# Turning twelve tiles of softmax probabilities: 32x32 blocks on VectorE and moves by DMA instead of TensorE transposes

**Profile.** How to read it: one execution, slowest core, us unless ns; L and a number is a source line. 1 busy time by engine, 2 the same in 40 slices (tenths; PEclk the granted TensorE clock), 3 DMA queues, 4 the chain that set the end, 5 groups by cost and what they waited for, 6 DMA issues and landing times.

```text
span 1160.7 us, 18580 instructions
## 1 busy us (share of the span) xinstructions
PE 1156.2 (100%) x7523; PEld 1123.0 (97%) x7523; DVE 861.0 (74%) x1154; ACT 495.9 (43%) x836; POOL 0.7 (0%) x6
## 2 busy tenths in 40 slices
PE   9999999999999999999999999999999999999999
PEld 7999998989999999999999999999999999999999
DVE  7786789788788892367887878697346787777778
ACT  6554464445544542245434333344233533333334
POOL 0000000000000000000000000000000000000000
PEclk9999999999999999999999999999999999999999
DMA  7396894979887989938786877748894877776762
GB/s 274 147 356 242 295 348 178 355 283 353 327 319 296 374 343 327 333 143 325 307 286 228 313 254 272 261 166 278 253 361 165 338 265 263 254 267 253 265 254 90
DMA packets 73593, 319.53 MB, mean 275 GB/s; under 512 B 7388, under 2 KB 14500, under 8 KB 57124
## 3 DMA queue, kind: packets, MB, share of 16 engines
q1 hardware_dynamic: 72788, 316.90, 73.9%
q10 hardware_dynamic: 720, 1.44, 0.3%
HBM read 221.81 MB, written 96.51 MB: 274 GB/s over the span
## 4 chain that ended last, share of the span: by engine, by line
PE 98%; DMA 1%; SPq 0%; issue 0%; DVE 0%
PE ps L712 22%; PE ps L713 22%; PE ps L714 22%; PE ps L1157 20%; PE ps L1065 11%; DMA late<-in_k 1%; PE ps L740 1%; PE ps L721 1%; PE ps L729 1%; PE ps L767 0%; SPq L423 0%; PE ps L839 0%; SPq L430 0%; SPq L433 0%; SPq L436 0%
## 5 line engine op out<-in xcount | busy, mean ns | idle before, releaser
L1157 PE MATMUL ps<-hw,w2s 128*128 128x384 f32 x1320 | 231.4, 334 | 0.0
L1157 PEld LDWEIGHTS ps<-hw,w2s 128*128 128x128 f32 x1320 | 229.0, 188 | 0.0
L1288 ACT ACTIVATE ps<-ps 128x384 f32<-128x384 f32 (+1 forms) x185 | 92.1, 503 | 197.4 <-PE ps L714 187.3
L712 PE MATMUL ps<-x,wab 128*128 128x384 f32 x500 | 167.5, 335 | 0.0
L714 PE MATMUL ps<-x,wab 128*128 128x384 f32 x500 | 167.1, 334 | 0.0
L713 PE MATMUL ps<-x,wab 128*128 128x384 f32 x500 | 167.0, 334 | 0.0
L1288 ACT ACTIVATE hw<-xraw 128x768 fp32r<-128x768 f32 x112 | 94.6, 846 | 164.1 <-DVE xraw L2423 86.9
L712 PE MATMUL ps<-x,w1s 128*128 128x384 f32 x448 | 150.2, 335 | 0.0
L714 PE MATMUL ps<-x,w1s 128*128 128x384 f32 x448 | 149.7, 334 | 0.0
L713 PE MATMUL ps<-x,w1s 128*128 128x384 f32 x448 | 149.7, 334 | 0.0
L1065 PE MATMUL ps<-w,h 128*128 128x512 f32 x576 | 133.0, 391 | 0.0
(11 more groups left out here) (214 smaller groups left out, 1776.1 us busy)
## 6 DMA issues: line engine op xcount, KB each, us to landing
wab<-kept_ab SPq DMA_DIRECT2D x70, 512.0 KB, 5.7
w1s<-kept_w SPq DMA_DIRECT2D x32, 1024.0 KB, 6.3
w2s<-kept_w SPq DMA_DIRECT2D x16, 2048.0 KB, 7.6
w1s<-kept_w SPq DMA_DIRECT2D x16, 1536.0 KB, 6.2
w2s<-kept_w SPq DMA_DIRECT2D x16, 1536.0 KB, 6.2
kept_ab<-wab SPq DMA_DIRECT2D x42, 512.0 KB, 4.8
raw<-in_w SPq DMA_DIRECT2D x16, 1024.0 KB, 10.0
kept_w<-w SPq DMA_DIRECT2D x16, 1024.0 KB, 12.7
```

The costliest lines, as they stand in the source:

```text
L712: pe.matmul(dst, stat(HI), mov(HI), start=first, stop=False, skip_group_check=True)
L1157: return pe.matmul(ps[:, first_bank + s, 0:N], w2s[:, n, w_part, at:at + P], hw[:, H_PLACE[n], h_part, kt, :], start=begins, stop=ends, sk ...
L1288: return act.activation(dst, src, ACT.Copy)
```

**Starting point.**

| | before |
|---|---|
| median of 3 runs, us | 1162.32 |
| profiled execution, us (span) | 1162.55 (1160.7) |
| TensorE busy | 1156.2 us, 100% |
| VectorE busy | 861.0 us, 74% |
| ScalarE busy | 495.9 us, 43% |
| TensorE's share of the chain that ended last | 98% |
| SyncE's DMA queue, share of 16 engines | 73.9% |
| granted TensorE clock | 1.0 |

**Reference program.**

```python
def _attn_ref(q, k, v):                      # 4 batches, 8 heads, 576 tokens, 64 wide
    # chunks of 64 tokens attend to themselves alone
    scores = scale * np.matmul(q_c, k_c.transpose(0, 1, 2, 4, 3))
    scores = scores - np.max(scores, axis=-1, keepdims=True)
    attn = np.exp(scores)
    attn = attn / (np.sum(attn, axis=-1, keepdims=True) + 1e-09)
    return np.matmul(attn, v_c)

x = attention, as 2304 tokens x 512
x = (x @ w_a) * (x @ w_b) @ w_out            # d_ff 1536
for e in range(4):                           # moe2, F 1024
    h = np.maximum(x @ w1[e], 0.0)
    out += p[:, e:e + 1] * (h @ w2[e])
```

**Change tried.** For tiles 6 to 17 TensorE no longer transposes and ScalarE no longer copies the turned tile back. VectorE transposes the tile in 32x32 blocks into a second buffer (`spare`, `pb`, or the q slot), and eight DMAs of 32 partitions x 256 elements (32 KB each) on SyncE's queue put the blocks in place. Now the keys of one head lie on the partitions of one half, so v of these tiles is laid out by token, and `attend` and the copy of its result follow that order with the same number and size of matmuls. In T = 0 the moves of a pair are issued at w = 2, 4, 6 behind the stores of `kept_w1`; in T = 1 at w = 1, 3, 5, and there the loads of the next q and k come later. The sixteen moves of a pair have to land before `attend_moved`.

```diff
+        def slot_moved(t):
+            return slot_p(t).rearrange("p (i h c) -> p h i c", i=2, h=HEADS)
+        def crossed(t):
+            return slot(t, 0) if t >= 2 * TILES else pb[:, 0:512] if t % 2 else spare[:, :]
+        def moved_by(t):
+            return 16 * MOVES * (t - TURNED_FROM + 1)
...
+            def move_blocks(t):                                     # SyncE
+                sp.wait_ge(p_crossed, t - TURNED_FROM + 1)
+                for b in range(2):
+                    for i in range(2):
+                        for j in range(2):
+                            to, at = BLK * b + 32 * j, BLK * b + 32 * i
+                            sp.dma_start(slot_p(t)[to:to + 32, 256 * i:256 * (i + 1)],
+                                         crossed(t)[at:at + 32, 256 * j:256 * (j + 1)]).then_inc(p_moved, 16)
...
                         sp.dma_start(kept_w1[w, :, w1_part(n)], w1[:, w1_part(n)].bitcast(F32)).then_inc(w1_kept, 16)
                     if w == PH - 1:
                         store_w2_sums(w)
+                    if w in (2, 4, 6):
+                        move_blocks(t - 2)
+                        move_blocks(t - 1)
                     sp.wait_ge(w2_lo, 2 * w + 2)
...
-                    if T < NTH - 1 and w in (1, 3):                 # later_windows
-                        sp.wait_ge(scored, t + 1)
-                        load_qk(t + 1)
-                        load_qk(t + 2)
+                    if T < NTH - 1 and w in (1, 3, 5):
+                        move_blocks(t - 1)
+                        move_blocks(t)
...
+                    if T < NTH - 1 and w in (1, 3):
+                        sp.wait_ge(scored, t + 1)
+                        sp.wait_ge(p_moved, moved_by(t))
+                        load_qk(t + 1)
+                        load_qk(t + 2)
...
                 if w in (2, 4, 6):                                  # second_part, TensorE
                     pe.wait_ge(t_set, 2 * Q + 2)
-                    attend(t - 2, 2)
-                    attend(t - 1, 2, 256)
+                    pe.wait_ge(p_moved, moved_by(t - 1))
+                    attend_moved(t - 2, 2, 0)
+                    attend_moved(t - 1, 2, 256)
...
-                if w in (1, 3, 5):
-                    pe.wait_ge(t_set, 2 * Q + 2)
-                    turn_p(t - 1, 2)
-                    turn_p(t, 3)
...
-                if turn_here:                                       # make_h, TensorE
-                    pe.wait_ge(t_set, 2 * Q + 2)
-                    turn_p(t - 1, BE[0])
-                    turn_p(t, BE[1])
...
+            def cross(t):                                           # VectorE
+                dve.wait_ge(p_set, t + 1)
+                if TILES + 2 <= t < 2 * TILES:
+                    dve.wait_ge(p_moved, moved_by(t - t % 2 - 1))
+                dve.transpose(crossed(t).rearrange("p (j h c) -> p j h c", j=2, h=HEADS),
+                              slot_p(t).rearrange("p (h j c) -> p j h c", j=2, h=HEADS)).then_inc(p_crossed, 1)
...
+                if w in (1, 3, 5):                                  # first_phase
+                    cross(t - 1)
                 add_out(w, 5)
+                if w in (1, 3, 5):
+                    cross(t)
...
                 if turn_here:                                       # later_phase
                     normalise(t - 1)
+                    cross(t - 1)
                     normalise(t)
+                    cross(t)
```

More of the change, by code:

```diff
@@ L26 @@
 PH = 2 * E
+MOVES, TURNED_FROM = 8, TILES
 DM = 512
@@ L117, in build @@
             att = sb(over, "att", [P, 2, 4, 512])
-            sb(over, "skip_pT", [P, 512])
+            spare = sb(over, "spare", [P, 512])
             xraw = sb(over, "xraw", [P, 4, 2, N])
@@ L306, in build @@
         scored, p_turned, attended = map(sem, ("scored", "p_turned", "attended"))
+        p_crossed, p_moved = sem("p_crossed"), sem("p_moved")
         half_way = sem("half_way")
@@ L742, in attend, with attend_moved @@
                                              slot_pT(t)[rows, 2 * r + m, BLK * b:BLK * (b + 1)],
+                                             start=True, stop=True, skip_group_check=True)
+                last.then_inc(attended, 1)
+            def attend_moved(t, bank, column):
+                pe.wait_ge(v_in[qk_slot(t)], 16 * loads(t))
+                for u in range(2):
+                    for m in range(2):
+                        at = column + BLK * (2 * u + m)
+                        for b, r in ((0, 0), (1, 1), (0, 1), (1, 0)):
+                            rows = slice(BLK * b, BLK * (b + 1))
+                            last = pe.matmul(ps[BLK * r:BLK * (r + 1), bank + b, at:at + BLK].rearrange(
+                                                 "p (i c) -> p i c", i=2),
+                                             slot_v(t)[rows, u, r, m, :], slot_moved(t)[rows, 4 * r + 2 * m + u],
                                              start=True, stop=True, skip_group_check=True)
@@ L1002, in first_part @@
                         pe.wait_ge(xf_set, TILES + scored_by(w - 3))
-                    if s == 0 and w in (2, 4, 6):
-                        pe.wait_ge(pT_set, TILES + w)
                     make_set(0, s, S3, T3, BE[s], True).then_inc(p7_made, 1)
@@ L1106, in make_h @@
                 if attend_here:
-                    attend(t - 2, BE[0])
-                    attend(t - 1, BE[0], 256)
+                    pe.wait_ge(p_moved, moved_by(t - 1))
+                    attend_moved(t - 2, BE[0], 0)
+                    attend_moved(t - 1, BE[0], 256)
                 if score_here:
@@ L1181, in make_out @@
                 pe.wait_ge(t_set, 2 * Q + 2)
-                if attention_in(T, w)[1]:
-                    pe.wait_ge(pT_set, t + 1)
                 final = T == NTH - 1 and w == PH - 1
@@ L1340, in save_x, with save_moved @@
                     copy(xf_at(T, F22)[:, :, at:at + P], features(bank, column)[:, 1]).then_inc(xf_set, 1)
+            def save_moved(t, bank, column):
+                T, at = t // TILES, t % 3 * P
+                act.wait_ge(attended, t - t % 2 + 2)
+                for u in range(2):
+                    place = PLACES[1][(F11, F12)[u] if t % TILES < 3 else (F21, F22)[u]]
+                    last = copy(xf(T)[:, place, :, at:at + P].rearrange("p m (b c) -> p m b c", b=2),
+                                ps[:, bank:bank + 2, column + P * u:column + P * (u + 1)].rearrange(
+                                    "p b (m c) -> p m b c", m=2))
+                last.then_inc(xf_set, 1)
             def round_sum(T, a):
@@ L1655, in first_phase @@
                     hi_h("C12", s, ps[:, BB[s], 0:N])
-                if w in (1, 3, 5):
-                    save_pT(t - 1, 2)
-                    save_pT(t, 3)
                 if w < PH - 1:
@@ L1678, in first_phase @@
                 if w in (2, 4, 6):
-                    save_x(t - 2, 2)
-                    save_x(t - 1, 2, 256)
+                    save_moved(t - 2, 2, 0)
+                    save_moved(t - 1, 2, 256)
                 if w == 6:
@@ L1717, in later_phase @@
                 if attend_here:
-                    save_x(t - 2, BE[0])
-                    save_x(t - 1, BE[0], 256)
+                    save_moved(t - 2, BE[0], 0)
+                    save_moved(t - 1, BE[0], 256)
                 if not attend_here:
@@ L1734, in later_phase @@
                     copy(x2[:, S4, HI], xr(5)).then_inc(x2_hi, 1)
-                if turn_here:
-                    save_pT(t - 1, BE[0])
-                    save_pT(t, BE[1])
                 if score_here:
@@ L2712 @@
     qk = ((2, 2, 4, 2, 3, 3, 64, 64), (4, 0, 5, 3, 7, 1, 2, 6), (18, 128, 512))
+    vs = [((2, 2, 2, 2, 2, 3, 3, 64, 64), (5, 0, 6, first, 7, other, 4, 2, 8), (18, 128, 512))
+          for first, other in ((3, 1), (1, 3))]
     ab = ((2, 2, 128, 6, 2, 128), (3, 2, 1, 4, 0, 5), (6, 128, 4, 256))
@@ L2716 @@
         'k': laid(inputs['k'], *qk),
-        'v': laid(inputs['v'], (2, 2, 2, 2, 2, 3, 3, 64, 64), (5, 0, 6, 3, 7, 1, 4, 2, 8), (18, 128, 512)),
+        'v': np.concatenate([laid(inputs['v'], *vs[n])[part] for n, part in enumerate((slice(0, TURNED_FROM),
+                                                                                       slice(TURNED_FROM, 18)))]),
         'wab': np.concatenate([laid(inputs['moe_w_a'], *ab), laid(inputs['moe_w_b'], *ab)], axis=3
```

**Effect.** New time over old: 1.0223, so slower.

| | before | after |
|---|---|---|
| median, us | 1162.48 (6 runs) | 1188.4 (6 runs, 1187.07 to 1189.1) |
| ratio of after to before | | 1.0223, 95% interval 1.0212 to 1.0234 |
| profiled execution, us (span) | 1162.55 (1160.7) | 1187.07 (1185.3) |
| mean granted TensorE clock | 1.0 | 0.988 |

The change makes the kernel 2.2% slower. One run of the kernel before took 1423.27 us against 1162.1 to 1162.5 for the rest; it is left out of the ratio.

The account below looks back on a forecast made before the run. TensorE was taken to bound the kernel everywhere, at 98% of the chain of waits. 1162.3 less 4.7 of transposes gained plus 3 x 7.5 of stalls gave 1180 us, range 1166 to 1192 in 8 cases of 10.

Parts of the forecast that it names:

- The direction: Whole kernel: slower after the change, chance 0.82; faster 0.15, within 0.2% 0.03.
- The main cause, which was forecast: First third, three windows: moves queued behind w1 stores land about 248 to 250, so TensorE stands still 21 to 26 us.
- The rival that small moves slip past the long stores: First third: small SBUF moves land before 241 beside the long stores, leaving only the gain, about 1158 us; faster had 0.15.
- The step that failed: Whole kernel: every wait TensorE gets is lost time, counted at its own length, as 3 x 7.5 us.
- The gain of 4.7 us: Attention of six pairs: TensorE drops eight transposes a pair, 0.79 us each pair, and feels little of VectorE's block transposes.
- The second third: Moves issued a window ahead of use there: no wait expected, so 2.4 us of the gain is kept.

**Why the prediction came out as it did.**

The forecast was 1180 us within 1166 to 1192, slower; measured were 1188.4 us, 25.9 us more than before. The direction and the cause of the stalls held. One term of the sum was missing, and that the total still fell inside the range is owed to the range's width. Of the 8.4 us between forecast and result 5.8 are that term (the half clock) and 1.2 the stalls, which were 23.7 us long and not 22.5; 1.3 us is what the median lies above the profiled execution.

**The main cause, which was forecast: the moves stand in SyncE's queue behind 3.5 MB of stores of w1, and TensorE waits for them at the attention.** It stood still for 23.7 us in three windows of the first third, 7.6 to 8.1 us each; the forecast was 7 to 8.5 us each, worked out from the landing of the last of these stores. Shown by two runs: with nothing changed but the moves put ahead of those stores, the wait fell to 3.0 us and the time to 1171.3 us; with half of the moves left out at the same place, 20.3 us of wait and 1183.1 us were left. The waits and the clock behind them are all of it: with every move left out the kernel took 1157.4 us. (The Trainium skill, "DMA: Bandwidth & Descriptors", section "Queues, rings and completion order", says that descriptors on each DMA engine are consumed in ring order. The trace agrees: moves of 32 KB issued at 231.5 us took 13.8 us and those issued at 243 took 5.3.)

**The rival that small moves slip past the long stores was wrong.** In the first of the three windows none landed before 245 us, where TensorE was ready at 240.55. It would have given about 1158 us; that time came only in kernels in which nothing waited for the moves.

**The step that failed: the sum took a stall to cost its own length, and nothing more.** It was 1162.3 - 4.7 + 3 x 7.5 us. While TensorE stood still, the granted clock fell from 2.4 to 1.2 GHz, and the attention, the scores and the first output matmuls behind each stall ran at the lower level: 5.8 us more for the same matmuls. With it, the profiled execution before, 1162.55 us, less 4.8, plus 23.7 and 5.8 is 1187.25, and the profiled execution after took 1187.07 us. The other runs took up to 2 us more, which no trace shows.

**The gain of 4.7 us, from the eight transposes of each pair that TensorE no longer makes, was right.** With all moves left out and the rest of the change kept, the kernel took 4.8 us less than before. VectorE's block transposes took 0.70 to 0.71 us each in it, 0.69 was assumed, and delayed nothing that TensorE needs.

**The second third was right too:** the moves are issued a window ahead of their use there, TensorE waits for none of them, and the distance from one pair's attention to the next fell from 61.35 to 60.47 us.

**What the prediction didn't have, and what cost little here:** the issues themselves. Sixteen moves take 14.3 us of SyncE's queue in the changed kernel and 11.5 to 11.8 in the two other places that were tried, and whatever is behind them waits. In the changed kernel issues and bytes of half the moves together were worth 3.4 us of the wait; in a better place they become the main cost. With block transposes and moves a window earlier, where they land in time, the kernel took 1169.1 us: in the first window the store of the w2 sums was issued 2.8 us later and took 2.3 us longer to land behind the loads of q and k that had been held up too. In all VectorE waited 14.3 us for these stores and TensorE 8.3 us for VectorE. With half of those moves left out it took 1157.1 us, but its probabilities are incomplete. No kernel with all sixteen moves beat the kernel before; the best, with ScalarE issuing the early ones, took 1164.8 us. So neither of the two better places brings the gain by itself; the moves probably have to become cheaper to issue as well, or be spread further than over the two queues of that kernel, and no run tried either. That no order of sixteen issues would do was not shown.

**What to carry to other kernels.**

A small DMA lands, as here, only when the megabytes issued ahead of it on its queue have landed: add up what stands before it, take the landing of the last of them from the trace, and compare it with the time at which the consumer gets there. Then count the issues as well, 0.6 to 1 us for each of these, as time taken from every later store or load of that queue, and follow who waits for the completion of those. And when a fully busy TensorE gets waits like these of 7.6 to 8.1 us, add the stretch behind each that runs at 1.2 GHz: here 5.8 us on 23.7 us of waits, a quarter as much again.

**What the runs showed of the hardware.**

- A wait of TensorE of 7.6 to 8.1 us halved its granted clock, and the clock was full again 3 to 6 us after work resumed. In the kernel with the moves a window earlier, a wait of 3.44 us had the same effect: the clock was 0.50 in the 2 us behind it, and the next fp32r matmuls of 384 columns took 0.52 us instead of 0.33. After the last stall of the changed kernel the lower clock lasted longest, from 396 to about 401.8 us.
- An issue of a 32 KB move took 0.59 us (median) on SyncE in the second third, and 0.83 to 0.95 us in the mean behind the stores. On ScalarE a first eight took 1.0 us each and held up the engine's own work (its roundings began at 219.43 us instead of 215.74), and a second eight took 0.6 us each while these roundings ran and didn't slow them.
- A block transpose of 128 x 512 fp32 on VectorE took 0.69 to 0.71 us in the changed kernel, hardly more than an elementwise pass over the same tile (0.69 us), with a permuted order of the blocks on both sides.
